# Linear attention and two dense layers on one core: the last outputs split by bank, and the loads and splits of the first tile reordered

## The edit

The last two block_out are replaced by a loop over the three banks of outputs, so that one bank is complete after each six of the eighteen matmuls; ScalarE copies banks 0 and 2, VectorE bank 1, and three DMA on two queues store them. In the last pair of blocks the numerator of the last pair (n_of_e) and its logarithm stand ahead of what finishes the pair before. In the first tile, chunk 5 is split by the DMA path in place of TensorE, chunk 4 is split after the first block, block_in waits for four low parts in place of six, the loads of weights 9 to 15 come behind the loads of steps 6 to 8, the scan of step 6 comes later on VectorE, and the splits on ScalarE are spread over blocks 1 to 13, one or two at a place. numerator is parted into cubic and quadratic, with other work between them, and one wait of GpSimd is another one.

```diff
 FREE = BLOCKS - FB
-BY_PE = 6
-FIRST = 6
-SPLITS1 = {0: (6, 7, 8), 4: (9, 10, 11, 12), 8: (13, 14, 15)}
+BY_PE = 5
+LATER = {4: (9, 10, 11), 5: (12, 13, 14, 15)}
+SPLITS1 = {1: (5,), 3: (6, 7), 5: (8,), 7: (9, 10), 9: (11, 12), 11: (13, 14), 13: (15,)}
 SPLITS2 = {86: (0,), 88: (1,), 90: (2,), 92: (3,), 94: (4, 5), 96: (6, 7), 98: (8, 9), 100: (10, 11), 102: (12, 13),
...
 h_abs h_u h_k e_made q_made w_made p_made logged inverted t_made z_made g_made g_high g_low
-e_clamped n_made x2_out x2_high x2_low out_copied""".split()
+e_clamped n_made x2_out x2_high x2_low out_copied bank_summed out_high out_low""".split()
 
...
 
-            for f in range(BY_PE, FIRST):
-                add_raw(0, f)
             for n in range(BLOCKS):
...
                 elif n % 4 == 1:
-                    e.wait_ge(S["x_low"], SPT + n // SPT + 1)
+                    e.wait_ge(S["g_made"], n // 2)
                 elif n % 4 == 2:
...
                 e.tensor_tensor(t2, t2, t1, ALU.mult).then_inc(S["q_made"], 1)
-                for f in SPLITS1.get(n - 3, ()):
+                for f in SPLITS1.get({0: n + 1, 3: n}.get(n % SPT), ()):
                     add_raw(0, f)
...
             load_v(5)
-            for f in range(8, FB):
-                load_w(0, f)
+            load_w(0, 8)
             for c in range(SPT, STEPS):
...
                     load_alpha(c + 3)
+                for f in LATER.get(c, ()):
+                    load_w(0, f)
                 lay_x(c)
...
             e.dma_start(x2_dram[TILES - 1], XO[:, :]).then_inc(S["x2"], 16)
-            for i in range(TILES):
+            for i in range(TILES - 1):
                 if 2 + i < TILES:
...
                             XO[:, :].rearrange("p (a n) -> p a n", a=KT)).then_inc(S["y_out"], 16)
+            e.wait_ge(S["out_high"], 1)
+            e.dma_start(out[0:P, (TILES - 1) * TILE:TOKENS], XO[:, 0:TILE]).then_inc(S["y_out"], 16)
+            e.wait_ge(S["out_low"], 1)
+            e.dma_start(out[P:2 * P, (TILES - 1) * TILE:TOKENS], XO[:, TILE:2 * TILE]).then_inc(S["y_out"], 16)
             e.wait_ge(S["x2"], 16 * TILES)
-            e.wait_ge(S["y_out"], 16 * TILES)
+            e.wait_ge(S["y_out"], 16 * (TILES + 2))
 
...
                     if f < BY_PE:
-                        e.wait_ge(S["w1_low"], BY_PE)
+                        e.wait_ge(S["w1_low"], max(f + 1, 4))
                     else:
...
                     keep_warm(4)
-                for f in ((), (0,), (1,), (2, 3), (4, 5))[c]:
+                for f in ((), (0,), (1,), (2, 3), ())[c]:
                     split_w(f)
...
                 block_in(n)
+                if n == 0:
+                    split_w(4)
                 if n >= 6:
...
                 block_in(n)
-            for n in range(2 * BLOCKS, 2 * BLOCKS + 7):
-                block_out(n - 7)
+            for n in range(2 * BLOCKS - 7, 2 * BLOCKS - 2):
+                block_out(n)
+            e.wait_ge(S["g_low"], BLOCKS)
+            for j in range(KT):
+                wj = slice(KT * P + j * P, KT * P + (j + 1) * P)
+                for f in (FB - 2, FB - 1):
+                    b = f % GB
+                    e.matmul(bank[j], WH[:, f, wj], GH[:, b, :], start=False, stop=False)
+                    e.matmul(bank[j], WH[:, f, wj], GL[:, b, :], start=False, stop=False)
+                    last = e.matmul(bank[j], WL[:, f, wj], GH[:, b, :], start=False, stop=f == FB - 1)
+                last.then_inc(S["bank_summed"], 1)
 
...
 
-            def invert(n):
+            def log_q(n):
                 t1, t2, _, _ = work(n)
...
                 e.activation(t1, t2, ACT.Ln, bias=ONE_EPS if n < BLOCKS else TWO).then_inc(S["logged"], 1)
+
+            def inverse(n):
+                t1 = work(n)[0]
                 e.wait_ge(S["logged"], n // 2 + 1)
                 e.activation(t1, t1, ACT.Exp, scale=-1.0).then_inc(S["inverted"], 1)
+
+            def invert(n):
+                log_q(n)
+                inverse(n)
 
...
             copy_kt(4)
+            w1_low(2)
             e.wait_ge(S["x_low"], SPT)
             for to, of in itertools.islice(x_place(SPT - 1), 3, 6):
                 e.dma_start(to.bitcast(F32), of.bitcast(F32)).then_inc(S["x_laid"], 16)
-            w_high(0, 4)
-            w1_low(2)
             w1_low(3)
             inverse_decay(5)
             e.wait_ge(S["coef"], 16)
             e.activation(CA[:, 6:8], CF[:, 4:6], ACT.Abs).then_inc(S["abs_b"], 1)
-            w_high(0, 5)
-            w1_low(4)
-            w1_low(5)
-            for f in range(BY_PE, FIRST):
-                w_high(0, f)
-                w_neg(0, f)
+            w_high(0, 4)
             for n in range(0, FREE, SPT):
...
                     copy_kt(c + 1)
+                if n == 0:
+                    w1_low(4)
+                for f in SPLITS1.get(n + 1, ()):
+                    w_high(0, f)
+                    w_neg(0, f)
                 rational(n + 1)
...
                 rational(n + 3)
-                for f in SPLITS1.get(n, ()):
+                for f in SPLITS1.get(n + 3, ()):
                     w_high(0, f)
...
                         w_neg(1, f)
-                g_high(n - 2)
+                if n < 2 * BLOCKS - 2:
+                    g_high(n - 2)
                 if n == BLOCKS + 8:
                     x2_high(TILES + 1)
-                invert(n)
+                log_q(n)
+                if n == 2 * BLOCKS - 2:
+                    g_high(n - 2)
+                inverse(n)
                 if n % FB == 0 and BLOCKS < n < 2 * BLOCKS - FB:
                     x2_high(n // FB + 1)
             g_high(2 * BLOCKS - 2)
-            copy_out(2 * TILES - 1)
+            e.wait_ge(S["y_out"], 16 * (TILES - 1))
+            e.wait_ge(S["bank_summed"], 1)
+            e.activation(XO[:, 0:TILE], bank[0], ACT.Copy, scale=-1.0).then_inc(S["out_high"], 1)
+            e.wait_ge(S["bank_summed"], 3)
+            e.activation(XO[:, 2 * TILE:3 * TILE], bank[2], ACT.Copy, scale=-1.0).then_inc(S["out_high"], 1)
+            e.wait_ge(S["out_high"], 2)
+            e.dma_start(out[2 * P:3 * P, (TILES - 1) * TILE:TOKENS], XO[:, 2 * TILE:3 * TILE]).then_inc(S["y_out"], 16)
 
...
 
-            def numerator(n):
+            def cubic(n):
+                t3 = work(n, 1)[2]
+                e.wait_ge(S["h_u"], n + 1)
+                e.tensor_tensor(t3, t3, h_bank(n), ALU.mult).then_inc(S["w_made"], 1)
+
+            def quadratic(n):
                 _, _, t3, t4 = work(n, 1)
-                h = h_bank(n)
-                e.wait_ge(S["h_u"], n + 1)
-                e.tensor_tensor(t3, t3, h, ALU.mult).then_inc(S["w_made"], 1)
                 if n // 2 >= COUPLES:
                     e.wait_ge(S["g_low"], n // 2 - COUPLES + 1)
                 e.wait_ge(S["w_made"], n + 1)
-                e.scalar_tensor_tensor(t4, t3, NEG_A[1], h, ALU.add, ALU.mult).then_inc(S["p_made"], 1)
+                e.scalar_tensor_tensor(t4, t3, NEG_A[1], h_bank(n), ALU.add, ALU.mult).then_inc(S["p_made"], 1)
 
...
                 mask(c, 0)
+                newton_a(c + 1)
                 decayed_k(c + 1)
-                newton_a(c + 1)
                 newton_b(c + 1)
...
             scan(SPT + 1)
-            scan(SPT + 2)
             mask(SPT, 1)
...
                     newton_b(c + 1)
-                    decayed_state(c + 1)
                 if n:
...
                     decayed_q(c + 1)
-                numerator(n)
+                if n == 0:
+                    scan(SPT + 2)
+                cubic(n)
+                if c + 1 < STEPS:
+                    decayed_state(c + 1)
+                quadratic(n)
                 if n:
                     corrected(n - 2)
+                cubic(n + 1)
                 x_low(c)
-                numerator(n + 1)
+                quadratic(n + 1)
                 if n:
...
                 quotient(n)
-                numerator(n + 2)
+                cubic(n + 2)
+                quadratic(n + 2)
                 corrected(n)
-                numerator(n + 3)
+                cubic(n + 3)
+                quadratic(n + 3)
             g_low(FREE - 4)
...
                 corrected(n - 2)
+                cubic(n)
+                cubic(n + 1)
+                quadratic(n)
+                quadratic(n + 1)
+                g_low(n - 2)
+                if n == FREE + 4:
+                    x2_low(TILES)
                 for f in SPLITS2.get(n - 2, ()):
                     if f in BY_DVE:
                         w_low(f)
-                numerator(n)
-                numerator(n + 1)
-                g_low(n - 2)
-                if n == FREE + 4:
-                    x2_low(TILES)
             correction(BLOCKS - 2)
...
                 clamp(n)
-                corrected(n - 2)
+                if n < 2 * BLOCKS - 2:
+                    corrected(n - 2)
                 n_of_e(n)
+                if n == 2 * BLOCKS - 2:
+                    corrected(n - 2)
```

(3 more changed lines are left out.)

## The program it belongs to

```python
def _attn_ref(q, k, v, alpha):            # (4, 8, 768, 48) each
    for t in range(S):
        state = alpha[:, :, t, :, None] * state + np.einsum('bhd,bhe->bhde', k[:, :, t], v[:, :, t])
        y[:, :, t] = np.einsum('bhd,bhde->bhe', q[:, :, t], state)
def _moe_ref(x, w_in, w_out, a, b):       # x 3072x384, w_in 384x2048, w_out 2048x384
    h = x @ w_in; h2 = h * h; h3 = h2 * h
    P = a[0] + a[1] * h + a[2] * h2 + a[3] * h3
    Q = 1.0 + np.abs(b[0]) * np.abs(h) + np.abs(b[1]) * h2
    return (P / (Q + 1e-06)) @ w_out
def _moe2_ref(x, w_in, w_out):
    h = x @ w_in
    sp = np.where(h > 20.0, h, np.log1p(np.exp(np.minimum(h, 20.0))))
    return (h * np.tanh(sp)) @ w_out
# result: _moe2_ref(_moe_ref(_attn_ref(...) laid out as 3072x384))
```

## Where the time went without the edit

| What | Value |
|---|---|
| median of three runs | 948.76 us |
| profiled execution: its time, its span | 947.96 us, 946.2 us |
| TensorE busy in the span | 918.1 us (97%) |
| VectorE, ScalarE, GpSimd busy | 869.3 us (92%), 675.0 us (71%), 145.7 us (15%) |
| chain that ended last: PE, DVE, ACT, issue | 72%, 13%, 6%, 4% |
| first block of the first layer starts on TensorE | 46.10 us |
| VectorE idle just before the scan at 58.12 us, released by the load of akq | 3.52 us |
| ScalarE copies and negates weights without a break | 60.33 to 65.25 us, 84.32 to 90.77 us |

### Profiler output for the unedited kernel

The page is one execution under the profiler, slowest core; times in us unless marked ns, Lnnn a source line. Parts: engine busy times, 40 slices in busy tenths (PEclk is TensorE's granted clock), DMA queues, the critical chain, the costliest instruction groups (busy, mean ns, idle before and its releaser), DMA issues.

```text
span 946.2 us, 14114 instructions
## 1 busy us (share of the span) xinstructions
PE 918.1 (97%) x5138; PEld 744.8 (79%) x5138; DVE 869.3 (92%) x1016; ACT 675.0 (71%) x848; POOL 145.7 (15%) x128
## 2 busy tenths in 40 slices
PE   8977999999999999999999999999999999999997
PEld 7656787877888778887888778888888888888885
DVE  7768899999999999999888899999999999999995
ACT  4599888888778887887897898565655555655652
POOL 0033322222222222222233221000000000000000
PEclk9979999999999999999999999999999999999999
DMA  9956532333222333220204294010010010000000
GB/s 260 237 144 118 112 85 60 86 71 90 56 55 55 88 82 74 64 79 17 84 36 144 89 209 76 33 67 1 0 67 1 1 68 1 34 0 1 34 1 33
DMA packets 42308, 66.58 MB, mean 70 GB/s; under 512 B 4736, under 2 KB 26240, under 8 KB 42240
## 3 DMA queue, kind: packets, MB, share of 16 engines
q1 hardware_dynamic: 38784, 57.23, 21.5%
q0 software_dynamic: 3024, 8.26, 5.1%
q10 hardware_dynamic: 432, 0.20, 0.1%
HBM read 46.80 MB, written 9.44 MB: 59 GB/s over the span
## 4 chain that ended last, share of the span: by engine, by line
PE 72%; DVE 13%; ACT 6%; issue 4%; POOL 2%; DMA 1%; SPq 0%; DVEq 0%; POOLq 0%; ACTq 0%
PE PS L436 11%; PE PS L437 11%; PE PS L438 11%; PE PS L456 10%; PE PS L458 10%; PE PS L457 10%; DVE T L828 2%; POOL T L210 2%; DVE T L818 2%; PE PS L352 2%; PE PS L380 1%; DMA LD<-akq 1%; PE PS L394 1%; DVE GL L833 1%; ACT T L577 1%
## 5 line engine op out<-in xcount | busy, mean ns | idle before, releaser
L436 PE MATMUL PS<-X,WH 128*128 128x512 f32 x576 | 232.4, 403 | 4.2 <-DVE T L789 4.1
L456 PE MATMUL PS<-GH,WH 128*128 128x512 f32 x576 | 224.8, 390 | 4.6 <-DVE GL L833 4.1
L437 PE MATMUL PS<-X,WH 128*128 128x512 f32 x576 | 226.6, 393 | 0.0
L438 PE MATMUL PS<-X,WL 128*128 128x512 f32 x576 | 226.2, 393 | 0.0
L457 PE MATMUL PS<-GL,WH 128*128 128x512 f32 x576 | 224.1, 389 | 0.0
L458 PE MATMUL PS<-GH,WL 128*128 128x512 f32 x576 | 224.1, 389 | 0.0
L586 ACT ACTIVATE GH<-T 128x1024 fp32r<-128x1024 f32 x96 | 101.6, 1059 | 130.1 <-DVE T L828 129.6
L210 POOL TENSOR_TENSOR T<-T 128x512 f32<-128x512 f32 x96 | 126.2, 1317 | 402.0 <-DVE T L818 130.8
L436 PEld LDWEIGHTS PS<-X,WH 128*128 128x128 f32 x576 | 109.3, 190 | 32.2 <-issue 9.0
L577 ACT ACTIVATE T<-T,CA 128x1024 f32<-128x1024 f32 x96 | 110.5, 1151 | 30.1 <-POOL T L210 27.0
L456 PEld LDWEIGHTS PS<-GH,WH 128*128 128x128 f32 x576 | 108.1, 188 | 29.8 <-DVE GL L833 6.2
(11 more groups left out here) (76 smaller groups left out, 1025.1 us busy)
## 6 DMA issues: line engine op xcount, KB each, us to landing
LD<-akq SPq DMA_DIRECT2D x20, 448.0 KB, 4.1
RAW<-w SPq DMA_DIRECT2D x21, 384.0 KB, 5.3
WL<-w POOLq DMA_DIRECT2D x21, 384.0 KB, 5.8
X<-XA SPq DMA_DIRECT2D x42, 144.0 KB, 2.7
x<-XO SPq DMA_DIRECT2D x6, 768.0 KB, 3.8
QK<-x SPq DMA_DIRECT2D x6, 768.0 KB, 4.3
y<-XO SPq DMA_DIRECT2D x6, 768.0 KB, 3.5
LD<-akq SPq DMA_DIRECT2D x20, 224.0 KB, 4.6
```

Of the source, the lines that this page charges most:

```text
L436: e.matmul(h, WH[:, f, wk], XH[:, b, k, :], start=k == 0, stop=False)
L437: e.matmul(h, WH[:, f, wk], XL[:, b, k, :], start=False, stop=False)
L438: last = e.matmul(h, WL[:, f, wk], XH[:, b, k, :], start=False, stop=k == KT - 1)
L456: e.matmul(bank[j], WH[:, f, wj], GH[:, b, :], start=start, stop=False)
```

## Measured

The edit saved 1.3% of the run time.

The changed kernel takes 935.59 us (median of four runs, 934.78 to 936.83) where the kernel before takes 948.33 us (four runs): a ratio of 0.9867, 95% interval 0.9845 to 0.9889, so 12.7 us less. They are less than the 12.7 us of the medians, in part because the changed kernel's profiled execution came 0.9 us later out of the opening, whose instructions are the same (the split of chunk 2 starts at 35.09 us, before at 34.20).

The account below looks back on a forecast made before the run. TensorE was taken to bound the kernel; 948.8 us less 9 us in the first tile and 1.8 us at the end gave 938 us, range 931 to 945.5.

Parts of the forecast that it names:

- TensorE bounds: Whole kernel: TensorE busy 918.1 of 946.2 us, idle only in the first tile and at the end.
- The wait for masks: First tile: TensorE's 2.7 us wait, behind a scan whose load lies behind eight loads of weights, was expected to go.
- Waits that hang on ScalarE: First tile: TensorE's waits for numerators (3.7 us) and decayed k (5.5 us), through VectorE; spread splits shorten, don't remove them.
- The first blocks start 2 to 4 us earlier: First tile: expected from the chunk leaving TensorE and the scan taken off the masks, as part of the 9 us.
- pool of 19 us: First tile: 11.9 us of TensorE's waits plus 7 us of lost clock time; about half, 9 us, expected back.
- estimated clock loss: First tile: TensorE at half speed for about 13.6 and 3.6 us after gaps, some 7 us of lost time.
- The copy and store by bank: End: copy of 1.45 us and store of 3.9 us cut to one bank's, 0.9 and about 0.9 us less.
- the new order of the last pair: End: claimed to save nothing, as VectorE is busy throughout with the same instructions.
- The way to slower: First tile: late low parts of chunks 5 to 8 and third-group splits hold TensorE up, about 955 us; slower 0.05.

## Review

### Why the prediction was right

The main cause of the 11.1 us in the profiled executions is the first tile, 6.15 us of them at the start of block 16. Three edits together bring it: the loads behind which the attention's load had been queued, the splits spread over ScalarE, and the earlier first block. With all three put back block 16 started 6.9 us later and the kernel took 943.8 us. The rest is 2.5 us between the layers, 2.1 us at the end, and 0.3 us between blocks 16 and 88.

- *TensorE bounds, so what comes off its gaps comes off the total.* Right. The 6.15 us won by block 16 are 6.46 us at block 88, and every later gain is added to them.
- *The wait for masks goes, as the load that holds the scan up comes first.* Right. It was 2.7 us and is gone; with the loads of weights alone put back ahead VectorE's scan waited 6.1 us for its load and TensorE 5.3 us for the masks.
- *Waits that hang on ScalarE become shorter but stay.* Right in kind: 9.2 us became 7.3, and with the splits lumped again TensorE waited 5.0 and 4.0 us for the decayed k. But 3.1 us of new waits, for low parts and outputs on their way by DMA, took that back and more.
- *The first blocks start 2 to 4 us earlier.* Right: block 0 started 3.7 us earlier, and with the split of chunk 4 and a scan put back ahead of it, it started 2.7 us later again, and block 16 2.65 us later.
- *11.9 us of waits and 7 us lost to the halved clock make a pool of 19 us, and half of it comes back: 9 us in the first tile.* The mis-sized term: 6.15 us came by the start of block 16. From the split of chunk 2 to block 16 the two kernels compare like this (stretch, its length, TensorE busy, clock), before and then after:

```profile
34.20:135.28 101.08, 88.30 (x576) 0.92 0.59 139
```

```profile
35.09:129.13 94.04, 83.44 (x570) 0.96 0.64 152
```

  The stretch is 7.0 us shorter, though it began 0.9 us later. Idle time gave 2.2 us (12.8 to 10.6). Busy time gave 4.9 us: the six matmuls of chunk 5's split had taken 1.8 us of it (42.43 to 44.27), and the other 3.0 us are matmuls that no longer run at the lower clock. So under half of the estimated clock loss and a fifth of the idle time came back. Nor do the two parts of the pool simply add. In the kernel with only the end put back, whose first tile is the same code, the granted clock stayed at 1.00 throughout this stretch. By its busy time the lower clock cost the kernel before 6.3 us (88.30 - 1.84 - 80.17) and the changed one 3.3 (83.44 - 80.17). But of these 3.3 us only 1.0 us shows in the length of the stretch (93.06 against 94.04), as TensorE idled longer:

```profile
33.74:126.80 93.06, 80.17 (x570) 1.00 0.66 156
```

- *The copy and store by bank save 1.8 us, the new order of the last pair nothing.* Right: 2.2 us from the last matmul on, of them 0.85 by the copy (1.45 to 0.60) and 1.35 by the store (3.9 to 2.5, where 0.9 was forecast); with the old end, the order included, the wait of the last blocks was 1.55 us, against 1.56.
- *What was left out:* the low halves of the second layer's first chunks, moved behind the low halves of the activations in the last 16 blocks of the first layer. It brought 2.5 us, and made up for the first tile. Ahead of the numerators such a subtraction ran beside GpSimd's two multiplications, which took 3.13 us in place of 2.56. They lie in a loop with VectorE's last product of a pair, ScalarE's logarithm and exponential and VectorE's next two products; a pair took 9.28 us in it and now takes 8.70, while TensorE needs 8.16 (472.93 - 464.77, blocks 80 to 82). The lag came out as TensorE's waits for the low halves of the activations around the layers' border, 2.5 us before and 0.5 us after. With this one move undone the stretch took 69.0 us again, against 66.7.
- *The way to slower, low parts that come late and hold blocks up:* the waits came, 2.0 us, but only as a part of what was saved.

So the sum, 10.8 us, was near the measured 12.7 in part by luck: a term that was too large stood in for one that was missing.

### What to carry to other kernels

Undoing single parts overstates them when they shorten the same waits: here 4.5, 4.3 and 2.7 us one by one were 6.9 us together, so undo them together too before adding up. Follow the start of each block in both traces; where the distance changes is where an edit acted, and that finds gains that nobody had counted, as the 2.5 us between the layers. Here the queue of loads acted as an order of priority: in the kernel before, the 224 KB that VectorE needed next stood behind weights that were needed tens of us later, and landed 10.7 us after they were issued; with the weights put behind them they landed within 4.3 us.

### What the runs showed of the hardware

VectorE's subtraction with both inputs in SBUF took 0.95 us wherever it stood, but beside it a pair of GpSimd's multiplications took 3.14 us in place of 2.56; beside the numerators, which read one input from PSUM, they stayed at 2.56 us. The Trainium skill states in "GPSIMD Engine Reference", section "1. Specifications", that GpSimd shares its SBUF interfaces with VectorE and contends with its instructions that have two SBUF inputs. The trace agrees, with 0.58 us for one such instruction of 0.95 us.

The same gap of TensorE did not always cost clock. In the profiled execution of the changed kernel it idled 3.4 us before 65.58 us, and the matmuls behind it came every 0.43 us in place of 0.23, the lower of its two levels (1.2 and 2.4 GHz), for about 3 us; from 89.4 us on they did so once more for about 3 us. In the execution with the old end, which has the same first tile, its longest wait there was 3.4 us too and the granted clock stayed at 1.00 from 60 to 100 us. The wait in both, and that clock:

```profile
65.58 1.01 PE L343 MATMUL PS<-IDENT,QK 112*128 112x112 f32 x4 [3.38 <-DVE QK L755]
```

```profile
64.45 0.60 PE L339 MATMUL PS<-IDENT,QK 112*128 112x112 f32 x4 [3.42 <-DVE QK L732]
```

```profile
60.00:80.00 20.00, 14.68 (x102) 11.33 (x100) 18.61 (x26) 19.68 (x28) 7.37 (x7) 1.00 0.81 198
80.00:100.00 20.00, 17.23 (x86) 13.71 (x87) 17.84 (x26) 19.69 (x27) 7.43 (x8) 1.00 0.72 148
```

Its block 16 started 2.3 us earlier, at 126.80 us against 129.13, but the clock in the first tile accounts for only a part of that: block 0 was already 1.1 us earlier (41.24 against 42.36). That part comes from the opening, where the first 52 matmuls, the same in all eight kernels, took 7.45 us in this execution, 8.81 in that of the changed kernel and 7.78 in that of the kernel before:

```profile
1.77 8.81 PE L336 MATMUL PS<-ONES,IDENT 128*128 128x128 f32 x52 [1.77 <-POOL IDENT L181]
```

```profile
1.77 7.45 PE L332 MATMUL PS<-ONES,IDENT 128*128 128x128 f32 x52 [1.77 <-POOL IDENT L181]
```

A difference of 1 us in the opening and of another 1 us in the first tile between two single executions thus needn't come from the code. Counted from the split of chunk 2, the parts of the first tile put back one by one cost 4.6, 4.3 and 3.2 us and all three together 7.9 us, so by this count too they cost less together than their sum.
